# The first layers of experts 1 to 3 in seven half-size products a pair of hidden blocks

## The diff under test

For experts 1 to 3, each pair of hidden blocks (2p, 2p+1) is seen as a 2 by 2 matrix of blocks: weights cut in two halves of 256 input rows and two hidden blocks, tokens cut in two halves of 256. Its `up` is made by seven block products (Winograd's form of Strassen's scheme) of 6 matmuls with 256 columns, in place of 24 matmuls with 512 columns. Expert 0 keeps the old form. The sums of weights (`w_forms`) are made by GpSimd, the sums of x (`x_forms`, 16 DVE operations for each of six batches) once during expert 0; they and copies of x go through DRAM (`x_rows`) into two slots, which ACT's DMA queue loads for every chunk (`load_forms`). The product banks are put together by ACT copies and DVE adds. `g_hi` and `g_lo` have two slots, not four. Probabilities come as 512 at a time. Multiplying the outputs of a chunk is done in the first pair of the next.

```diff
+HC = TC // 2
+YR = 4
+GR = 2
+FORM = 4 * HC
+FORMS = 7
+XC = 2 * DB * TC
+XSPLIT = FORMS * FORM
...
-            g_hi = sb("g_hi", [P, 4, TC], F32R, moe)
-            g_lo = sb("g_lo", [P, 4, TC], F32R, moe)
-            y_part = sb("y_part", [P, DB, TC], F32, moe)
...
+            g_hi = sb("g_hi", [P, GR, TC], F32R, moe)
+            g_lo = sb("g_lo", [P, GR, TC], F32R, moe)
+            s_hi = sb("s_hi", [P, FB // 2, 3, HC], F32R, moe)
+            s_lo = sb("s_lo", [P, FB // 2, 3, HC], F32R, moe)
...
+            for piece in range(FB + 2, (E_N + 1) * FB):
+                e, f = (piece - 2) // FB, (piece - 2) % FB
+                if 1 <= e < E_N:
+                    sp.wait_ge(w_step, w_forms_of(e, f // 2) + W_FORM)
+                piece_load(piece, piece % 2)
...
+            def w_forms(e, p):
+                base = w_forms_of(e, p)
+                a11, a12, a21, a22 = (w_raw[r][:, k * HC:(k + 1) * HC] for r in range(2) for k in range(2))
+                s1 = [w_block(w, 2 * p + 1, 0) for w in (w_hi, w_lo)]
+                s2, s3, s4 = ([s[:, p, form, :] for s in (s_hi, s_lo)] for form in range(3))
+                a, b, d = form_a[:], form_b[:], form_c[:]
...
+                def split(form, sums, step):
+                    gp.wait_ge(w_step, base + step)
+                    gp.tensor_scalar(form[0], sums, 1.0, 1.0, ALU.mult, ALU.mult).then_inc(w_step, 1)
+                    gp.wait_ge(w_step, base + step + 1)
+                    gp.tensor_tensor(form[1], sums, f32(form[0]), ALU.subtract).then_inc(w_step, 1)
...
+                gp.tensor_tensor(a, a21, a22, ALU.add).then_inc(w_step, 1)
+                split(s1, a, 1)
+                gp.tensor_tensor(b, a, a11, ALU.subtract).then_inc(w_step, 1)
+                split(s2, b, 4)
+                gp.tensor_tensor(d, a11, a21, ALU.subtract).then_inc(w_step, 1)
+                split(s3, d, 7)
+                gp.tensor_tensor(a, a12, b, ALU.subtract).then_inc(w_step, 1)
+                split(s4, a, 10)
+            def next_pieces(e, scaled):
+                for p in range(FB // 2):
+                    for f in (2 * p, 2 * p + 1):
+                        up_piece(e, f)
+                    if not scaled:
+                        w_forms(e + 1, p)
+                    for f in (2 * p, 2 * p + 1):
+                        down_piece(e, f, scaled)
...
+            for e in range(E_N - 1):
+                add_y(e, 0)
+                add_y(e, 1)
+                next_pieces(e, False)
+                add_y(e, 2)
...
+            def load_forms(use):
...
+                act.dma_start(f32(x_all[:, base:base + split]), x_rows[use % NC, :, 0:split]).then_inc(slot_in[use % 2], 16)
+                act.dma_start(f32(rest), x_rows[use % NC, :, split:]).then_inc(slot_in[use % 2], 16)
...
-                    act.wait_ge(g_used, FB * n + f + 1)
-                    act.activation(g_hi[:, f % 4, :], bank[:, f % 4, :], ACT.Relu).then_inc(g_hi_done, 1)
+                    act.wait_ge(g_used, 4 + FB * n + f - GR + 1)
+                    act.activation(g_hi[:, f % GR, :], bank[:, f % 4, :], ACT.Relu).then_inc(g_hi_done, 1)
...
+            def pair_hi(n, q, p):
+                even, odd = 2 * p, 2 * p + 1
+                act.wait_ge(form_full, EVENTS * q + 1)
+                act.wait_ge(c11_done, q + 1)
+                act.activation(u1[:], bank[:, p % 2, 0:HC], ACT.Copy).then_inc(u1_done, 1)
+                act.wait_ge(form_full, EVENTS * q + 3)
+                act.wait_ge(c12_done, 1 + q)
+                act.activation(u2[:], bank[:, p % 2, 0:HC], ACT.Copy).then_inc(u2_done, 1)
+                act.wait_ge(g_lo_done, FB * n + even + 4)
+                act.activation(c_odd[:], bank[:, 3, 0:HC], ACT.Copy).then_inc(w5_done, 1)
+                if p == 0:
+                    load_forms(n - NC + 1)
+                act.wait_ge(c12_done, 1 + q + 1)
+                act.activation(g_hi[:, even % GR, :], c_even[:], ACT.Relu).then_inc(g_hi_done, 1)
+                act.wait_ge(c22_done, q + 1)
+                act.wait_ge(g_used, 4 + FB * n + odd - GR + 1)
+                act.activation(g_hi[:, odd % GR, HC:TC], c_odd[:], ACT.Relu)
+                act.wait_ge(form_full, EVENTS * q + 6)
+                act.activation(g_hi[:, odd % GR, 0:HC], bank[:, p % 2, 0:HC], ACT.Relu).then_inc(g_hi_done, 1)
...
+            def scale_y(n, d):
+                dve.wait_ge(g_used, 4 + FB * n + FB)
+                dve.wait_ge(p_loaded, 16 * (n + 1))
+                dve.wait_ge(y_added, DB * n + d + 1)
+                dve.tensor_tensor(y_part_of(n, d), bank[:, Y0 + d, :], p_now[:],
+                                  ALU.mult).then_inc(y_scaled, 1)
...
+            def pair_lo(n, q, p):
+                even, odd = 2 * p, 2 * p + 1
+                first = p == 0
+                dve.wait_ge(form_full, EVENTS * q + 2)
+                dve.wait_ge(u1_done, q + 1)
+                dve.wait_ge(g_lo_done, FB * n + even + 3)
+                dve.tensor_tensor(c_even[:, 0:HC], bank[:, 2, 0:HC], u1[:], ALU.add).then_inc(c11_done, 1)
+                dve.wait_ge(form_full, EVENTS * q + 4)
+                dve.wait_ge(w5_done, q + 1)
+                dve.tensor_tensor(c_odd[:], bank[:, p % 2, 0:HC], c_odd[:], ALU.add).then_inc(c22_done, 1)
+                if first:
+                    scale_y(n - 1, 0)
+                dve.wait_ge(form_full, EVENTS * q + 5)
+                dve.wait_ge(u2_done, q + 1)
+                dve.wait_ge(c11_done, q + 2)
+                dve.tensor_tensor(c_even[:, HC:TC], bank[:, 3, 0:HC], u2[:], ALU.add).then_inc(c12_done, 1)
+                if first:
+                    scale_y(n - 1, 1)
+                dve.wait_ge(g_hi_done, FB * n + even + 1)
+                dve.scalar_tensor_tensor(out=g_lo[:, even % GR, :], in0=c_even[:], scalar=0.0, in1=f32(g_hi[:, even % GR, :]),
+                                         op0=ALU.max, op1=ALU.subtract).then_inc(g_lo_done, 1)
+                if first:
+                    scale_y(n - 1, 2)
+                dve.wait_ge(g_hi_done, FB * n + odd + 1)
+                dve.scalar_tensor_tensor(out=g_lo[:, odd % GR, HC:TC], in0=c_odd[:], scalar=0.0,
+                                         in1=f32(g_hi[:, odd % GR, HC:TC]), op0=ALU.max, op1=ALU.subtract)
+                dve.scalar_tensor_tensor(out=g_lo[:, odd % GR, 0:HC], in0=bank[:, p % 2, 0:HC], scalar=0.0,
+                                         in1=f32(g_hi[:, odd % GR, 0:HC]), op0=ALU.max, op1=ALU.subtract).then_inc(g_lo_done, 1)
+                if first:
+                    scale_y(n - 1, 3)
...
+            def product(b, w_at, x_at, start):
+                for dd in range(2):
+                    hi, lo = (w[:, dd * P:(dd + 1) * P] for w in w_at)
+                    xh, xl = x_at[dd]
+                    pe.matmul(bank[:, b, 0:HC], hi, xh, start=(start and dd == 0), stop=False, skip_group_check=True)
+                    pe.matmul(bank[:, b, 0:HC], hi, xl, start=False, stop=False, skip_group_check=True)
+                    mm = pe.matmul(bank[:, b, 0:HC], lo, xh, start=False, stop=(dd == 1), skip_group_check=True)
+                return mm
+            def pair(n, e, c, p):
+                q = pair_of(e, c, p)
+                a11, a12 = ([w_block(w, 2 * p, k) for w in (w_hi, w_lo)] for k in range(2))
+                s1, a22 = ([w_block(w, 2 * p + 1, k) for w in (w_hi, w_lo)] for k in range(2))
+                s2, s3, s4 = ([s[:, p, form, :] for s in (s_hi, s_lo)] for form in range(3))
+                use = NC * (e - 1) + c
+                b11, b21, b22, t1, t2, t3, t4 = ([[form_block(use, form, part, dd) for part in range(2)] for dd in range(2)]
+                                                 for form in range(FORMS))
+                late = (n - 1, FB - 2) if p == 0 else (n, 2 * p - 2)
+                u = p % 2
+                pe.wait_ge(up_split, FB * e + 2 * p + 2)
+                pe.wait_ge(g_lo_done, FB * n + 2 * p + 2)
+                product(u, a11, b11, True).then_inc(form_full, 1)
+                pe.wait_ge(c11_done, q + 1)
+                product(2, a12, b21, True).then_inc(form_full, 1)
+                pe.wait_ge(c12_done, q + 1)
+                pe.wait_ge(w_step, w_forms_of(e, p) + 3)
+                product(3, s1, t1, True)
+                pe.wait_ge(u1_done, q + 1)
+                pe.wait_ge(w_step, w_forms_of(e, p) + 6)
+                product(u, s2, t2, False).then_inc(form_full, 1)
+                if p >= 1:
+                    pe.wait_ge(down_split, FB * e + 2 * p - 1)
+                down(late[0], late[1])
+                pe.wait_ge(u2_done, q + 1)
+                pe.wait_ge(w_step, w_forms_of(e, p) + 9)
+                product(u, s3, t3, False).then_inc(form_full, 1)
+                if p >= 1:
+                    pe.wait_ge(down_split, FB * e + 2 * p)
+                down(late[0], late[1] + 1)
+                pe.wait_ge(w5_done, q + 1)
+                pe.wait_ge(w_step, w_forms_of(e, p) + W_FORM)
```

(198 more changed lines are left out.)

93 lines of the change are left out of this document (62 added, 31 removed).

## The computation

```python
def _moe_ref(x, domain_probs, w1, w2):      # x (1536, 512), w1 (4, 512, 1024), w2 (4, 1024, 512)
    p = domain_probs / (domain_probs.sum(-1, keepdims=True) + 1e-09)
    out = np.zeros((N, D), dtype=np.float32)
    for e in range(E):
        h = np.maximum(x @ w1[e], 0.0)
        out += p[:, e:e + 1] * (h @ w2[e])
    return out
```

## Where the time went without the edit

| what | value |
|---|---|
| time before, median of 3 runs | 902.67 us (901.61 to 903.18) |
| the profiled execution | 901.05 us |
| its span | 898.9 us |
| PE busy | 890.7 us, 99% |
| DVE, ACT, POOL (GpSimd) busy | 377.5, 287.1, 371.1 us |
| chain that ended last | PE 97% |
| granted TensorE clock | 1.00 |
| window 422 to 465 us (a chunk) | PE 43.00, DVE 8.01, ACT 4.79, POOL 10.72 us busy |
| window 465 to 509 us (a last chunk of an expert) | PE 44.00, DVE 8.01, ACT 4.79, POOL 29.63 us busy |
| `g_hi` on ACT, 128x512, and `g_lo` on DVE | 598 and 692 ns each |

### Profiler output for the unedited kernel

How to read it: one execution, slowest core, us unless ns; L and a number is a source line. 1 busy time by engine, 2 the same in 40 slices (tenths; PEclk the granted TensorE clock), 3 DMA queues, 4 the chain that set the end, 5 groups by cost and what they waited for, 6 DMA issues and landing times.

```text
span 898.9 us, 12972 instructions
## 1 busy us (share of the span) xinstructions
PE 890.7 (99%) x4440; PEld 766.5 (85%) x4440; DVE 377.5 (42%) x735; ACT 287.1 (32%) x590; POOL 371.1 (41%) x366
## 2 busy tenths in 40 slices
PE   8999999999999999999999999999999999999998
PEld 6999999999888888888888888888888888888886
DVE  7888889889312121212021221212121212855563
ACT  6888889889311111101010101010111111322222
POOL 7378754564462057502066401167220388411110
PEclk9999999999999999999999999999999999999999
DMA  6776667752340002200012100022100022000001
GB/s 195 182 210 194 163 177 201 194 146 65 92 188 0 0 23 93 70 0 0 0 47 93 47 0 0 0 69 73 45 0 0 0 70 71 12 23 18 18 24 47
DMA packets 25163, 64.05 MB, mean 71 GB/s; under 512 B 5441, under 2 KB 7617, under 8 KB 25001
## 3 DMA queue, kind: packets, MB, share of 16 engines
q1 hardware_dynamic: 23064, 58.53, 22.6%
q10 hardware_dynamic: 2064, 5.11, 2.3%
HBM read 36.80 MB, written 3.31 MB: 45 GB/s over the span
## 4 chain that ended last, share of the span: by engine, by line
PE 97%; DVE 1%; DMA 0%; ACT 0%; issue 0%; SPq 0%; DVEq 0%
PE bank L1094 10%; PE bank L1095 10%; PE bank L1108 10%; PE bank L1096 10%; PE bank L1107 10%; PE bank L1109 10%; PE bank L1047 8%; PE bank L1024 7%; PE bank L1035 7%; PE bank L1129 2%; PE bank L1127 2%; PE bank L1161 2%; PE bank L1128 2%; PE bank L1160 2%; PE bank L1159 2%; PE bank L1008 2%
## 5 line engine op out<-in xcount | busy, mean ns | idle before, releaser
L901 DVE SCALAR_TENSOR_TENSOR g_lo<-bank,g_hi 128x512 fp32r<-128x512 f32 x96 | 66.4, 692 | 344.3 <-ACT g_hi L733 344.3
L733 ACT ACTIVATE g_hi<-bank 128x512 fp32r<-128x512 f32 x96 | 57.5, 598 | 456.9 <-PE bank L1096 456.9
L562 POOL TENSOR_TENSOR y_acc<-y_acc,y_part 128x512 f32<-128x512 f32 x48 | 60.9, 1305 | 268.7 <-DVE y_part L907 268.7
L839 DVE TENSOR_TENSOR pt_lo<-bank,pt_hi 128x384 fp32r<-128x384 f32 x192 | 97.3, 549 | 2.4 <-ACT pt_hi L666 2.4
L832 DVE TENSOR_SCALAR_CACHE_REDUCE masked<-bank 128x768 f32<-128x768 f32 x96 | 91.7, 956 | 14.2 <-PE bank L1024 7.5
L657 ACT ACTIVATE prob<-masked,row_min 128x768 f32<-128x768 f32 x96 | 90.1, 939 | 9.0 <-issue 5.3
L666 ACT ACTIVATE pt_hi<-bank 128x384 fp32r<-128x384 f32 x192 | 84.1, 491 | 26.8 <-PE bank L1035 26.8
L1035 PE MATMUL bank<-ident,prob 128*128 128x128 f32 x576 | 79.0, 272 | 0.4 <-DVE pt_lo L839 0.2
L1094 PE MATMUL bank<-x_hi,wa_hi 128*128 x192 | 74.8, 390 | 0.0
L1096 PE MATMUL bank<-x_hi,wa_lo 128*128 x192 | 74.7, 389 | 0.0
L1107 PE MATMUL bank<-g_hi,wa_hi 128*128 128x512 f32 x192 | 74.7, 389 | 0.0
(11 more groups left out here) (148 smaller groups left out, 1688.7 us busy)
## 6 DMA issues: line engine op xcount, KB each, us to landing
w_raw<-weights_in SPq DMA_DIRECT2D x40, 512.0 KB, 3.4
q_hihi<-q_hi SPq DMA_DIRECT2D x30, 192.0 KB, 4.0
k_raw<-k_t SPq DMA_DIRECT2D x8, 384.0 KB, 4.8
v_raw<-v_in SPq DMA_DIRECT2D x8, 384.0 KB, 5.0
rec_wide<-rec_rows SPq DMA_DIRECT2D x16, 192.0 KB, 3.4
p_all<-p_rows SPq DMA_DIRECT2D x1, 3072.0 KB, 10.7
out<-o_buf SPq DMA_DIRECT2D x12, 256.0 KB, 2.0
k_himask<-k_hi SPq DMA_DIRECT2D x15, 192.0 KB, 4.2
```

Source lines behind the costliest of these rows:

```text
L839: dve.tensor_tensor(pt_lo[:, m % PT, :], turned(m), f32(pt_hi[:, m % PT, :]), ALU.subtract).then_inc(pt_lo_done, 1)
```

## On the chip

The kernel now needs 1.1% more time.

The changed kernel takes 912.26 us (median; 911.34 to 913.7) against 902.68 us before it (901.61 to 903.18), measured together: a ratio of 1.0109, with a 95% interval of 1.0092 to 1.0127. That is slower by 9.6 us. I had predicted 891 us (884 to 902), so both the direction and the range were wrong.

The account below looks back on a forecast made before the run. The prediction took TensorE to bound the kernel throughout (PE busy 99%). Shorter pairs would save 10 to 16 us, likeliest 13.5, over 36 pairs, against waits of about 1.5 and perhaps 1 us: 891 us, range 884 to 902.

Parts of the forecast that it names:

- the 42 short matmuls of a pair: `up` of each hidden-block pair: 42 matmuls of 256 columns take 5.0 to 5.2 us, not 5.44, saving 0.27 to 0.45 us.
- the copy `u1`: Within a pair: ACT and DVE keep up, this copy being ready an estimated 0.3 us before the fourth product needs it.
- The wait for the last `g_lo` before expert 1: Start of expert 1: TensorE waits about 1.5 us, since with two slots it starts only after `down(5)`.
- It needs about 64 us of the 85 us that two chunks give, so this stays off the path.: GpSimd in last chunks: 13.4 us per pair, some 16 with waits and loads, against TensorE's 10.5; no cost expected.
- my own prices: GpSimd per pair: three full splits of 1.91 us, one half split, 12 half-size operations about 6.6 us; some 16 with waits.
- the end of expert 3: Where pieces are split pair by pair at the end of expert 3: may cost 1 us.
- The way to the other side that I named: GpSimd or the rings of two come late in each pair; TensorE loses 0.6 us in all 36, making 910 us.

## Review

### Why the prediction was wrong

**The main cause.** The change makes TensorE's work shorter and GpSimd's longer (371 to 466 us busy), and TensorE then waits for GpSimd, which splits the next expert's weights for it. Three waits of 4.7 to 4.8 us, each followed by microseconds at half the clock, cost about 22 us, and the start of expert 1 another 1.6, against 13 us gained. With GpSimd relieved of the splitting of the sums in experts 2 and 3 and of the multiplication by the gain, all else as changed, no such wait was left and the kernel took 891.6 us, 10.0 us less than the kernel before (which does this multiplication too, without TensorE waiting for it) and 20.7 us less than the changed one.

**Right: the matmuls.** I forecast 5.0 to 5.2 us for the 42 short matmuls of a pair and 13.5 us saved over 36 pairs, from a spacing of 0.119 to 0.123 us for 256 columns. The trace has 0.12 us and a pair in 10.52 us against 10.88, so 13.0 us. A short matmul costs more than half of a long one (0.120 against 0.2267 us), which turns an eighth fewer columns into 7% less time for the first layers.

**Right: ACT, DVE and the two slots of `g_hi` and `g_lo`.** ACT and DVE did keep up: an undisturbed pair has no wait in it, and in the pair at 411.15 us the copy `u1` was ready 0.75 us before the fourth product began (I had put it at 0.3). The wait for the last `g_lo` before expert 1 came as forecast: 1.5 us idle by the profile, 1.6 us of spacing (I had said 1.5).

**Wrong: "It needs about 64 us of the 85 us that two chunks give, so this stays off the path."** This was the step that failed: the work of GpSimd in the last chunk of an expert, set against the length of two chunks, was put at no cost. It cost 15.3 us in experts 2 and 3. It failed in four ways.

- The deadline was wrong. The fourth pair's pieces are not wanted at the end of the second chunk but when TensorE comes to that pair in it. In the trace the last chunk of expert 1 starts at 442.7 us and TensorE asks for them at 516.4 us, 73.7 us later; they were ready at 521.2 us. I had added up work for four pairs and compared it with a length of time, instead of following each piece to the moment at which it is used. With my own prices (three pairs of 16 us, then a full and a half split, 2.9 us) and a start 10.5 us into the chunk, when its first pair has been used (a term that I had left out), it would have been ready after 61.4 us, with 12 us to spare. Three terms of 17 us together ate that up:
- The start. GpSimd adds the outputs of the previous chunk ahead of the first piece, and these are ready only in the course of the last chunk: it began the pieces at 458.4 us, 15.7 us into the chunk and not 10.5. In the kernel before it began them 6.4 us into the chunk.
- The price of a half-size operation. I halved the durations of the full ones. A rounding of 128x256 took 407 ns where 128x512 takes 624, and a subtraction 740 ns where 128x512 takes 1,290. A pair took 17.3 us and more, not 16. Over three pairs and the two last splits that is 5 us.
- The loads. I did not ask when they move: the sums of x for the next chunk (3.7 MB) are loaded just when GpSimd asks for two raw weight pieces. One landed after 10.10 us instead of 3.96, and that pair took 24.3 us, 7 us more.

With the load of the x sums alone moved one pair later the kernel took 904.0 us, 8.2 us less. With that load left where it was, and the splits of the weight sums of experts 2 and 3 left out, it took 898.2 us, 14.1 us less, and the waits in the middle were gone. So the collision was the last push, and the added work was what had taken the lead away, which had been 30 us in the kernel before: of the 15.3 us lost in the middle, moving the load brings back about half and leaving out the work nearly all.

**Wrong: the end of expert 3 "may cost 1 us".** It cost 4.85 us idle and 1.7 us of slow clock. TensorE waited there for the last piece of first-layer weights. GpSimd started the last part's pieces 5.2 us after their places were free, behind the addition of a chunk's outputs to `y_acc` (5.7 us). The kernel before had only 0.2 us of lead here, which I had not looked at: its start was 5.4 us earlier, and its pieces, in another order, took 3.6 us less, against 4.0 us by which TensorE now asks later. Placing the addition behind the last first-layer pieces (with the load of the x sums one pair later) took that wait from 5.1 to 0.2 us and made a new one of 3.2 us behind it; by the medians 2.3 us were won, not clear of the noise. Leaving out the multiplication by the gain, beside the splits of the sums, took it away. How much the new order of splitting costs by itself was not run.

**Missing: the clock.** My sum had a price for a wait only as long as the wait. The three waits of about 5 us in the changed kernel were each followed by a stretch at a granted clock of 0.50, in which matmuls of 256 columns came 0.213 us apart and those of 512 columns 0.427. This added 1.7 to 2.6 us to each.

The way to the other side that I named, GpSimd or the rings late in each pair by 0.6 us, had the right engine but the wrong form: most pairs lost nothing and three places lost nearly everything. That its 910 us is so near the 912.3 measured is luck. I gave slower a chance of 0.10, far too little for an engine whose busy time rose by a quarter and which hands TensorE every weight.

The Trainium skill, "GPSIMD Engine Reference", section 4.1, says that GpSimd is about twice as slow as VectorE in elementwise operations with two inputs. The trace agrees roughly, with a factor of 1.7: 740 ns on GpSimd against 425 ns on DVE for an addition of 128x256 (that one with an input from PSUM). DVE was busy for 13.0 of the 40 us from 440 to 480 us, so it had room for some of the sums; that it would take them without new waits was not tried.

### What to carry to other kernels

When a change moves work from the engine that bounds the kernel to a helper that feeds it, don't compare totals: take the last piece that the helper delivers, add up what stands before it in the helper's own order (the waits for its loads and for its starting signal too), and set that against the moment at which the bounding engine asks for it. Price small operations by small ones in the trace, not by halving large ones, and lay the new bulk loads on the same time axis as the small loads that someone waits for. A delay in one load costs nothing while the helper has a lead, and all of it once the lead is gone. Look too for the places where the kernel before has no lead: there the whole of any lateness shows at once.

### What the runs showed that I had not expected

- The half clock after a wait does not follow from the wait's length alone. All five waits of 4.7 to 5.1 us seen in three kernels (the changed one, the one with the load of the x sums one pair later, the one without the splits of the sums) were followed by it; the slow clock cost 1.7 to 2.6 us each time in the changed kernel, and 2.9 us in the last part of the other two. In the kernel with the addition to `y_acc` moved behind the last first-layer pieces a wait of 3.2 us was not (clock 1.00 in the window of 762.4 to 766 us), nor was the 1.5 us wait ahead of expert 1. With only the load later, two waits of 1 us, 2 us apart, were followed by 3.4 us at 0.50 in expert 2, and two such waits in expert 3 of the same run were not (clock 1.00 from 651.4 to 654.8 us). In the kernel with the addition moved as well, the same two waits in expert 2 were not either. The first lines are of the kernel with the load later, the last of the one with the addition moved too:

```profile
517.80:521.10 3.30, 1.29 (x9) 0.94 (x9) 1.25 (x4) 0.18 (x1) 3.05 (x6) 1.00 0.00 0
521.10:524.50 3.40, 3.40 (x11) 3.01 (x12) 0.00 (x0) 0.66 (x2) 3.06 (x6) 0.50 0.02 5
```

```profile
521.00:524.50 3.50, 3.50 (x20) 3.00 (x20) 0.00 (x0) 0.66 (x2) 3.16 (x6) 1.00 0.02 5
```

  This may be why those two kernels spread over 5.6 and 6.5 us from run to run, while the one without the splits of the sums spread over 2.0; it was not tested.
- A cast of 128x256 on DVE, begun 1 us before GpSimd's memset of `y_acc`, took 6.43 us in one trace and ended with that memset, where the changed kernel's took 1.26 us beside it; TensorE waited 1.7 us for what stood behind it. It was seen once, and its cause was not looked into.
- The matmuls of 512 columns in a pair became slightly slower: of the 10.52 us of a pair, 42 short ones at 0.12 us take 5.04 and leave 5.48 us for 24 long ones, 0.228 us each against 0.2267 before. Over 36 pairs that is some 1.4 us. Why was not tested.
